# New per-engine orders for a chunked recurrence: one table for the steady turns, one for the lead-in, one for the last turns, and a second unit of block copies on ScalarE

**Profile.** The page is one execution under the profiler, slowest core; times in us unless marked ns, Lnnn a source line. Parts: engine busy times, 40 slices in busy tenths (PEclk is TensorE's granted clock), DMA queues, the critical chain, the costliest instruction groups (busy, mean ns, idle before and its releaser), DMA issues. The chain is left out here.

```text
span 1063.8 us, 21591 instructions
## 1 busy us (share of the span) xinstructions
PE 1004.1 (94%) x8760; PEld 845.9 (80%) x8760; DVE 525.7 (49%) x844; ACT 417.7 (39%) x960; POOL 246.9 (23%) x397
## 2 busy tenths in 40 slices
PE   6658999999999988999999999999989999999998
PEld 4547888888887867888888888888868888888886
DVE  7797788878753345533233232423336343343332
ACT  3325777777777634322222222222233211122111
POOL 5737878787864000000000000000000000000000
PEclk7655999999999999999999999999999999999999
DMA  7722555565334335300003000000004000000000
GB/s 188 183 68 64 133 147 147 136 149 137 96 75 125 93 88 171 102 1 30 1 1 87 1 1 1 0 0 0 0 0 114 25 1 26 1 25 25 0 25 25
DMA packets 53248, 66.23 MB, mean 62 GB/s; under 512 B 19944, under 2 KB 40680, under 8 KB 53160
## 3 DMA queue, kind: packets, MB, share of 16 engines
q1 hardware_dynamic: 53160, 65.00, 23.4%
HBM read 57.12 MB, written 7.86 MB: 61 GB/s over the span
## 5 line engine op out<-in xcount | busy, mean ns | idle before, releaser
L1319 DVE TENSOR_TENSOR hid<-gate,gbank 128x512 f32<-128x512 f32 x72 | 49.5, 687 | 199.1 <-ACT gate L1259 199.1
L1259 ACT ACTIVATE gate<-gbank 128x512 f32<-128x512 f32 x72 | 43.0, 598 | 224.3 <-PE gbank L1029 224.3
L1029 PE MATMUL mbank<-x_hi,w_hi 128*128 128x512 f32 x270 | 105.4, 390 | 0.0
L1029 PE MATMUL mbank<-x_hi,w_lo 128*128 128x512 f32 x270 | 105.1, 389 | 0.0
L1535 DVE TENSOR_TENSOR hid<-hid,mbank 128x512 f32<-128x512 f32 x72 | 49.5, 687 | 95.2 <-PE mbank L1029 92.1
L406 POOL TENSOR_TENSOR inv_step<-lab 128x150 f32<-128x150 f32 (+14 forms) x125 | 84.2, 673 | 36.6 <-DVE lab L414 27.2
L414 POOL TENSOR_TENSOR lab<-lab,inv_step 128x150 f32<-128x150 f32 (+14 forms) x125 | 86.2, 690 | 9.8
L1206 PE MATMUL gbank<-h_hi,o_hi 128*128 128x512 f32 x216 | 84.6, 391 | 4.2 <-DVE h_lo L1325 4.2
L1029 PE MATMUL gbank<-x_hi,g_hi 128*128 128x512 f32 x216 | 85.4, 395 | 1.9 <-PEq L166 1.9
L1029 PE MATMUL gbank<-x_hi,g_lo 128*128 128x512 f32 x216 | 85.0, 394 | 0.0
L1206 PE MATMUL gbank<-h_lo,o_hi 128*128 128x512 f32 x216 | 84.3, 390 | 0.0
(11 more groups left out here) (142 smaller groups left out, 2133.6 us busy)
## 6 DMA issues: line engine op xcount, KB each, us to landing
lent_w<-kb_in SPq DMA_DIRECT2D x12, 720.0 KB, 7.5
r_m<-rm_in SPq DMA_DIRECT2D x24, 360.0 KB, 3.9
lent_x<-w_in SPq DMA_DIRECT2D x10, 742.5 KB, 6.9
a_t<-a_in SPq DMA_DIRECT2D x12, 360.0 KB, 4.3
r_t<-r_in SPq DMA_DIRECT2D x11, 360.0 KB, 8.0
vu_rows<-v_in SPq DMA_DIRECT2D x24, 160.0 KB, 6.7
out<-o_sb SPq DMA_DIRECT2D x6, 640.0 KB, 3.2
x<-y_t SPq DMA_DIRECT2D x48, 60.0 KB, 3.7
```

What stands on the lines that cost most here:

```text
L1029: last = mm(out, w, x, start=n == 0, stop=n == len(seq) - 1)
L1259: nc.scalar.activation(gate[:, m % 2, :], p_gate[m % 2][:, :], ACT.Sigmoid).then_inc(gate_done, 1)
L1319: nc.vector.tensor_tensor(hid[:, m % 2, :], gate[:, m % 2, :], p_val[m % 2][:, :], op=ALU.mult).then_inc(hid_done, 1)
```

**Old kernel.**

- median of 3 runs: 1066.7 us (1065.67 to 1068.16)
- the profiled execution, its own time: 1065.62 us
- its span in the profile: 1063.8 us
- PE (TensorE) busy: 1004.1 us, 94%
- DVE (VectorE) busy: 525.7 us, 49%
- ACT (ScalarE) busy: 417.7 us, 39%
- POOL (GpSimd) busy: 246.9 us, 23%
- first matmul of the first feed-forward layer: 394.2 us
- GpSimd's first and last solve step: 84.7 and 332.0 us
- granted TensorE clock, 60 to 100 us: 0.50
- granted TensorE clock, 120 to 350 us: 1.00

**Reference program.**

```python
for t in range(S):                       # S = 768, 32 heads (batch 4 x 8) of 40 features
    y[:, :, t] = einsum('bhd,bhde->bhe', rt, state)
    Sa = einsum('bhde,bhe->bhd', state, at)
    state = state * wt[:, :, None, :] - einsum('bhd,bhe->bhde', Sa, bt) + einsum('bhd,bhe->bhde', vt, kt)
x = y.transpose(0, 2, 1, 3).reshape(3072, 320)
x = (1 / (1 + exp(-(x @ w_gate))) * (x @ w_val)) @ w_out             # d_ff 1536
out = maximum(maximum(x @ w1, x @ w2), x @ w3) @ w_out2              # d_ff 768
```

**Change tried.**

`TURN` and `LEAD` get other orders. The turns from 9 on no longer use `TURN` but a table of their own, `TAIL`, in which every piece is written with its pair. `LAB_ACT` goes from (5,) to (3, 5): ScalarE copies units 3 and 5, GpSimd units 0, 1, 2 and 4. The first loads are queued in another order. GpSimd's `solve` gets a wait for its own earlier copies. Nothing else is computed, and no piece changes in size.

```diff
+TAIL_FROM = 9
 TURN = {
     "PE": """
-    vx.0 ga.0 ga.1 vx.1 vt.0 ga.2 ga.3 t1.0 ga.4 ga.5 ty.2 t1.1 low.0 vt.1 vx.2 gr.0 kb.0 gr.1 low.1 vt.2 t2.0 t1.2
-    gr.2 ts.0 y.0 ts.1 inc.0 ty.0 gr.3 kb.1 t2.1 low.2 ts.2 y.1 gr.4 gr.5 ty.1 inc.1 t2.2 kb.2 y.2 inc.2
+    vx.0 ts.0 ty.2 ga.0 ga.1 vx.1 ga.2 ga.3 t1.0 ga.4 ga.5 vt.0 low.0 vx.2 kb.0 t2.0 t1.1 gr.0 vt.1 inc.0 kb.1 gr.1
+    low.1 t1.2 vt.2 gr.2 y.0 ts.1 gr.3 ty.0 t2.1 low.2 gr.4 ts.2 y.1 gr.5 ty.1 inc.1 kb.2 t2.2 y.2 inc.2
     """,
     "DVE": """
-    mask_a.0 mask_a.1 scan.0 mask_a.2 mask_a.3 mask_a.4 mask_a.5 scale_y.2 lab.0 first.0 first.1 mask_r.0 mask_r.1 head.0
-    scan.1 decay.0 mask_r.2 scale_y.0 head.2 mask_r.3 head.1 next.0 scale_a.0 scale_kb.0 head.3 mask_r.4 mask_r.5 scale_y.1 next.1
-    scale_kb.1 next.2 inv.0
+    mask_a.0 mask_a.1 scan.0 mask_a.2 mask_a.3 scale_y.2 mask_a.4 mask_a.5 scan.1 lab.0 first.0 first.1 mask_r.0
+    mask_r.1 decay.0 mask_r.2 mask_r.3 scale_y.0 scale_a.0 next.0 mask_r.4 mask_r.5 scale_y.1 next.1 scale_kb.0
+    next.2 scale_kb.1 inv.0
     """,
     "ACT": """
-    dm.0 b.0 am.2 b.1 vu.0 u1.0 lab.5 low.0 vu.1 u1.1 b.2 kb.0 vu.2 u2.0 low.1 u1.2 state.0 y.0 head.0 state.1 kb.1
-    state.2 low.2 u2.1 y.1 dm.1 u2.2 dm.2 am.0 kb.2 am.1 y.2
+    b.0 state.0 dm.0 am.2 b.1 u1.0 lab.3 lab.5 vu.0 low.0 b.2 kb.0 u2.0 vu.1 u1.1 kb.1 vu.2 u1.2 y.0 low.1 state.1
+    dm.1 u2.1 state.2 y.1 low.2 dm.2 kb.2 u2.2 am.0 y.2 am.1
     """,
     "POOL": """
-    lab.0 lab.1 lab.2 lab.3 lab.4 solve.0
+    lab.0 lab.1 lab.2 lab.4 solve.0
     """,
 }
 LEAD = {
...
     "ACT": """
-    kb.0.0 am.0.0 am.0.1 am.0.2 kb.0.1 am.1.0 dm.0.0 am.1.1 am.1.2 lab.0.5 lab.1.5 kb.0.2 kb.1.0 b.0.0 kb.1.1
+    am.0.0 am.0.1 kb.0.0 kb.0.1 am.0.2 am.1.0 lab.0.3 lab.0.5 am.1.1 am.1.2 am.2.0 lab.1.3 lab.1.5 am.2.1 kb.0.2
...
     "POOL": """
-    scale_kb.1.0 lab.0.0 scale_a.1.0 scale_kb.1.1 lab.0.1 lab.0.2 lab.0.3 lab.0.4 scale_kb.2.0 lab.1.0 lab.1.1
+    lab.0.0 lab.0.1 scale_kb.1.0 scale_a.1.0 scale_kb.1.1 lab.0.2 lab.0.4 lab.1.0 scale_kb.2.0 lab.1.1 scale_a.2.0
...
+TAIL = {
+    "PE": """
+    ty.7.2 vt.8.0 vx.9.0 vx.9.1 vt.8.1 vx.9.2 gr.8.0 t1.9.0 ts.9.0 gr.8.1 low.9.0 t1.9.1 gr.8.2 ts.9.1 y.8.0 t1.9.2
+    t2.9.0 low.9.1 ty.8.0 vt.8.2 gr.8.3 inc.9.0 gr.8.4 vt.9.0 gr.8.5 low.9.2 t2.9.1 y.8.1 ts.9.2 t2.9.2 ty.8.1
...
+    "DVE": """
+    mask_r.8.0 mask_r.8.1 scale_y.7.2 mask_r.8.2 mask_r.8.3 next.9.0 scale_y.8.0 mask_r.8.4 mask_r.8.5 scale_y.8.1
...
 }
@@ def steps(engine, turn):
+    if turn >= TAIL_FROM:
+        if turn == TAIL_FROM:
+            for word in TAIL[engine].split():
+                name, k, x = word.split(".")
+                yield name, int(k), int(x)
+        return
...
-LAB_ACT = (5,)
+LAB_ACT = (3, 5)
@@ sync: the first loads
             load_w(1)
+            load_w(2)
             load_kb(1)
             load_a(1)
-            load_w(2)
-            load_rm(0, 0)
+            load_r(1)
+            load_a(2)
             load_kb(2)
             load_w(3)
             load_v(0)
-            load_a(2)
...
@@ gpsimd
                     elif name == "solve":
                         pool.wait_ge(labt_done, k // 2 + 1)
                         pool.wait_ge(solve_v, N_DVE * (k // 2))
+                        pool.wait_ge(lab_kept_p, kept)
```

More of the change, by code:

```diff
@@ L69 @@
     "PE": """
[L70 to L73, removed]
+    ga.0.0 ga.0.1 ga.0.2 kb.0.0 kb.0.1 ga.0.3 ga.0.4 ga.0.5 kb.0.2 ga.1.0 ga.1.1 ga.1.2 ga.1.3 ga.1.4 ga.1.5 ga.2.0
+    ga.2.1 kb.1.0 kb.1.1 kb.1.2 kb.2.0 ga.2.2 vx.0.0 ga.2.3 ga.2.4 vx.0.1 ga.2.5 kb.2.1 ga.3.0 ga.3.1 ga.3.2 ga.3.3
+    ga.3.4 kb.2.2 vx.0.2 ga.3.5 kb.3.0 kb.3.1 kb.3.2 t1.0.0 t1.0.1 low.0.0 t1.0.2 low.0.1 low.0.2 t2.0.0 inc.0.0
+    t2.0.1 inc.0.1 t2.0.2 inc.0.2
     """,
     "DVE": """
[L76 to L79, removed]
+    scan.0.0 scan.0.1 decay.0.0 scale_kb.0.0 scale_a.0.0 scale_kb.0.1 scan.1.0 mask_a.0.0 scan.1.1 mask_a.0.1
+    mask_a.0.2 decay.1.0 mask_a.0.3 scan.2.0 mask_a.0.4 scan.2.1 mask_a.0.5 mask_a.1.0 mask_a.1.1 decay.2.0
+    mask_a.1.2 mask_a.1.3 scan.3.0 mask_a.1.4 mask_a.1.5 scan.3.1 lab.0.0 decay.3.0 solve.0.0 mask_a.2.0 solve.0.1
+    mask_a.2.1 solve.0.2 mask_a.2.2 solve.0.3 mask_a.2.3 solve.0.4 mask_a.2.4 solve.0.5 mask_a.2.5 mask_a.3.0
     solve.0.6 mask_a.3.1 solve.0.7 mask_a.3.2 solve.0.8 mask_a.3.3 solve.0.9 mask_a.3.4 mask_a.3.5 inv.0.0 lab.2.0
-    first.2.0 first.2.1 scan.4.0 scan.4.1 next.0.0 decay.4.0 next.0.1 scale_a.4.0 scale_kb.4.0 scale_kb.4.1
+    first.2.0 first.2.1 scan.4.0 scan.4.1 next.0.0 decay.4.0 next.0.1 scale_kb.4.0 scale_a.4.0 scale_kb.4.1
     next.0.2
@@ L84 @@
     "ACT": """
-    kb.0.0 am.0.0 am.0.1 am.0.2 kb.0.1 am.1.0 dm.0.0 am.1.1 am.1.2 lab.0.5 lab.1.5 kb.0.2 kb.1.0 b.0.0 kb.1.1
-    kb.1.2 am.2.0 am.2.1 dm.0.1 am.2.2 kb.2.0 am.3.0 lab.2.5 b.0.1 kb.2.1 am.3.1 am.3.2 b.0.2 kb.2.2 lab.3.5 u1.0.0
-    kb.3.0 u1.0.1 u1.0.2 low.0.0 u2.0.0 low.0.1 u2.0.1 kb.3.1 low.0.2 u2.0.2 am.4.0 am.4.1 kb.3.2 dm.0.2
+    am.0.0 am.0.1 kb.0.0 kb.0.1 am.0.2 am.1.0 lab.0.3 lab.0.5 am.1.1 am.1.2 am.2.0 lab.1.3 lab.1.5 am.2.1 kb.0.2
+    kb.1.0 kb.1.1 am.2.2 kb.1.2 lab.2.3 kb.2.0 am.3.0 dm.0.0 kb.2.1 dm.0.1 am.3.1 b.0.0 am.3.2 lab.2.5 lab.3.3
@@ L88 @@
+    kb.2.2 b.0.1 kb.3.0 b.0.2 kb.3.1 lab.3.5 u1.0.0 u1.0.1 low.0.0 u1.0.2 low.0.1 u2.0.0 u2.0.1 dm.0.2 kb.3.2
+    low.0.2 u2.0.2 am.4.0 am.4.1
     """,
     "POOL": """
-    scale_kb.1.0 lab.0.0 scale_a.1.0 scale_kb.1.1 lab.0.1 lab.0.2 lab.0.3 lab.0.4 scale_kb.2.0 lab.1.0 lab.1.1
-    scale_kb.2.1 lab.1.2 lab.1.3 lab.1.4 scale_a.2.0 lab.2.0 scale_kb.3.0 lab.2.1 lab.2.2 scale_a.3.0 scale_kb.3.1
-    lab.2.3 lab.2.4 lab.3.0 lab.3.1 lab.3.2 lab.3.3 lab.3.4 solve.2.0
+    lab.0.0 lab.0.1 scale_kb.1.0 scale_a.1.0 scale_kb.1.1 lab.0.2 lab.0.4 lab.1.0 scale_kb.2.0 lab.1.1 scale_a.2.0
@@ new lines @@
+    scale_kb.2.1 lab.1.2 lab.1.4 scale_kb.3.0 lab.2.0 lab.2.1 lab.2.2 scale_kb.3.1 scale_a.3.0 lab.2.4 lab.3.0
+    lab.3.1 lab.3.2 lab.3.4 solve.2.0
+    """,
+}
+TAIL = {
+    "PE": """
+    ty.7.2 vt.8.0 vx.9.0 vx.9.1 vt.8.1 vx.9.2 gr.8.0 t1.9.0 ts.9.0 gr.8.1 low.9.0 t1.9.1 gr.8.2 ts.9.1 y.8.0 t1.9.2
+    t2.9.0 low.9.1 ty.8.0 vt.8.2 gr.8.3 inc.9.0 gr.8.4 vt.9.0 gr.8.5 low.9.2 t2.9.1 y.8.1 ts.9.2 t2.9.2 ty.8.1
+    vt.9.1 inc.9.1 y.8.2 vx.10.0 gr.9.0 ts.10.0 ty.8.2 inc.9.2 gr.9.1 vx.10.1 y.9.0 gr.9.2 vt.9.2 ty.9.0 t1.10.0
+    vx.10.2 t1.10.1 low.10.0 gr.9.3 ts.10.1 gr.9.4 t1.10.2 low.10.1 t2.10.0 y.9.1 inc.10.0 ts.10.2 t2.10.1 low.10.2
+    gr.9.5 vt.10.0 ty.9.1 inc.10.1 vx.11.0 t2.10.2 vx.11.1 y.9.2 t1.11.0 ts.11.0 gr.10.0 inc.10.2 vt.10.1 ty.9.2
+    gr.10.1 ts.11.1 vx.11.2 t1.11.1 low.11.0 y.10.0 gr.10.2 vt.10.2 gr.10.3 ty.10.0 t1.11.2 t2.11.0 low.11.1
+    gr.10.4 y.10.1 gr.10.5 ts.11.2 ty.10.1 t2.11.1 low.11.2 vt.11.0 y.10.2 vt.11.1 gr.11.0 gr.11.1 ty.10.2 t2.11.2
+    gr.11.2 y.11.0 gr.11.3 ty.11.0 vt.11.2 y.11.1 gr.11.4 ty.11.1 gr.11.5 y.11.2 ty.11.2
+    """,
+    "DVE": """
+    mask_r.8.0 mask_r.8.1 scale_y.7.2 mask_r.8.2 mask_r.8.3 next.9.0 scale_y.8.0 mask_r.8.4 mask_r.8.5 scale_y.8.1
+    next.9.1 scale_y.8.2 next.9.2 mask_r.9.0 mask_r.9.1 inv.10.0 mask_r.9.2 mask_r.9.3 scale_y.9.0 mask_r.9.4
+    next.10.0 next.10.1 scale_y.9.1 mask_r.9.5 next.10.2 scale_y.9.2 mask_r.10.0 mask_r.10.1 mask_r.10.2
+    mask_r.10.3 scale_y.10.0 mask_r.10.4 mask_r.10.5 scale_y.10.1 mask_r.11.0 mask_r.11.1 head.0.0 scale_y.10.2 mask_r.11.2
+    mask_r.11.3 head.0.1 scale_y.11.0 head.0.2 head.0.3 mask_r.11.4 scale_y.11.1 mask_r.11.5 scale_y.11.2
+    """,
+    "ACT": """
+    dm.9.0 dm.9.1 vu.8.0 b.9.0 b.9.1 vu.8.1 u1.9.0 state.9.0 low.9.0 b.9.2 u1.9.1 state.9.1 y.8.0 u2.9.0 vu.8.2
+    u1.9.2 low.9.1 vu.9.0 low.9.2 u2.9.1 y.8.1 state.9.2 vu.9.1 dm.9.2 dm.10.0 y.8.2 u2.9.2 b.10.0 state.10.0
+    b.10.1 y.9.0 dm.10.1 u1.10.0 vu.9.2 b.10.2 low.10.0 u1.10.1 state.10.1 u2.10.0 low.10.1 y.9.1 u1.10.2
+    state.10.2 u2.10.1 low.10.2 dm.10.2 u2.10.2 b.11.0 b.11.1 vu.10.0 u1.11.0 y.9.2 state.11.0 vu.10.1 state.11.1
+    b.11.2 low.11.0 u1.11.1 y.10.0 vu.10.2 u2.11.0 low.11.1 u1.11.2 y.10.1 state.11.2 u2.11.1 vu.11.0 low.11.2
+    vu.11.1 y.10.2 u2.11.2 y.11.0 vu.11.2 head.0.0 y.11.1 y.11.2
+    """,
+    "POOL": """
@@ L369, in _ @@
             load_v(0)
-            load_a(2)
+            load_a(3)
+            load_kb(3)
+            load_a(4)
             load_v(1)
-            load_kb(3)
+            load_v(2)
+            load_rm(0, 0)
+            load_kb(4)
             load_rm(0, 1)
             load_w(4)
[L375 to L379, removed]
             for k in range(PAIRS - 2):
@@ L851, in _ @@
                         part = (C - 2) // SOLVE_PARTS
-                        solve_block(dve, nc.vector, 2 * part * x + 1 if x else 0, solve_0, 1 + part * x, 1 + part * x + part)
+                        solve_block(dve, nc.vector, 2 * part * x + 1 if x else 0, solve_0,
+                                    1 + part * x, 1 + part * x + part)
                     elif name == "first":
                         if x == 0:
```

(5 more changed lines are left out.)

**Predicted.** The prediction took GpSimd's round over two steady turns as the tightest bound, with TensorE at 97% limiting the gain. Unit 3 us, last turns 4 and lead-in 1 sum to 8 us, giving 1058.5 us, within 1045 to 1070.

**Outcome.** Faster: a run takes 0.5% less time than it did.

| | before | after |
|---|---|---|
| median, 6 runs each | 1066.62 us | 1060.78 us |
| ratio of the two, with its 95% interval | | 0.995 (0.9929 to 0.9971) |
| the profiled execution: own time, span | 1065.62, 1063.8 | 1059.37, 1057.7 |
| GpSimd's round of two turns, from one solve start to the next | 54.0 and 54.1 | 53.0 and 53.1 |
| of it: solve, copies, wait for VectorE | 39.7, 9.4, 5.0 | 37.6, 10.4, 5.0 |

The change made the kernel 0.5% faster. The two traces differ by 6.1 us, in rounded parts: about 0.5 us by pair 1, 2.1 us in the six steady turns (161.6 to 159.5), 0.8 us in the turn of pair 8 (27.0 to 26.1), 0.2 us in the last turns, 2.7 us after the recurrence. A single trace is a weak witness for parts this small: runs of one kernel on one chip spread over 2 to 9 us.

The account below looks back on a forecast made before the run.

Parts of the forecast that it names:

- GpSimd's round is the tightest: Steady turns: GpSimd's copies, the wait for VectorE and the solve bound two turns; in 120 us GpSimd is busy 99.
- TensorE at 97% won't let all of it through: Steady turns: TensorE, busy 58.2 of 60 us, lets through only part of the at most 8 us from the moved unit.
- The unit, 3 us: Steady turns: moving one unit's two copies to ScalarE takes 0.9 us a turn from GpSimd's round; 3 us gained.
- The last turns, 4 us: Last turns of the recurrence: orders made for them gain 1 us in each of four, 4 us.
- The lead-in, 1 us: Lead-in: earlier loads and copies on ScalarE cut its 14 us wait for GpSimd's scaled a; 1 us gained.
- The way to the other side: Recurrence: VectorE's scan before the transpose, and moved matmul waits, add 5 us, to 1072 us; slower by over 0.2%: chance 0.20.

**Why the prediction was right in its time and wrong in its terms.**

**The main cause.** The kernel became 0.5% faster (1060.8 for 1066.6 us) above all because one unit of block copies went from GpSimd to ScalarE. Moved alone, with every order left as it was, it gave a ratio of 0.9972 (0.9952 to 0.9992). The whole change with this unit given back to GpSimd gave 1.0016 (0.9998 to 1.0034), no gain at all. The way it acts goes through TensorE: in six steady turns TensorE is busy for 156.7 us before and 156.3 after, and its gaps went from 4.9 to 3.2 us. With the unit moved alone the gaps are 3.9 us; four traces of kernels with the unit moved and the new steady order have 3.1 to 3.6 us, two of the kernel before 4.9 and 5.3 us. How such a gap arises is read from the waits and not tested by itself: GpSimd copies late, VectorE waits with its transpose, and then masks late the gram block that TensorE needs.

**That GpSimd's round is the tightest.** At most before the change, and only just: of the 1.3 us that four copies fewer take from GpSimd's work in a round, 0.5 us came through with the unit moved alone (54.1 to 53.5 us). After the change, eight solve steps fewer (3.7 us a round) left the round at 53.1 us, and GpSimd waited 4.0 us a round for masks. Taking 12 small matmuls a turn from TensorE as well made the round 1.0 us shorter, but over five turns only 2.3 us came through of 4.8 us less TensorE work, and the rest came back as gaps. So TensorE's work is about half of the bound, and the other half was not found. "TensorE at 97% won't let all of it through" was the right part of that step.

**The unit, 3 us.** Right in size, and in the wait that it named, VectorE's for the copies (2.0 to 0.9 us in two rounds of the changed kernel): alone the unit measured 2.2 us by the medians (1062.96 for 1065.15 us) and 3.0 by the ratio, with an interval of 0.9 to 5.1.

**The last turns, 4 us.** This step failed. It took the steady turn for 24 us and the last ones for hardly shorter; by the state updates the steady turn is 26.9 us and the last ones 22.2. It also took VectorE's and GpSimd's idleness for room, where TensorE was busy 9.3 of 10 us. And it had no term for the loads. The table of the last turns gave nothing in the two traces: from pair 8's last state update to the next layer's first matmul, 78.3 us with it and 78.4 without. The timed runs put it at 0.995 of the kernel before with the table and 0.997 without, with overlapping intervals. The table does close TensorE's gaps up to 340 us, but then TensorE runs into a load of `r_m` (an input of the gram product) queued behind the next layer's inputs. It stands idle for 2.4 us, and the clock falls to a mean of 0.65 in the 10 us from 350 us on. With that load and what goes with it issued ahead of the inputs, the stretch took 73.4 us, and the kernel ran at 0.9891 of the one before (0.9862 to 0.9919). So the table with the loads moved was worth about 5 us, near the 4 forecast, and this change didn't get it. The loads were not moved without the table; there TensorE had no such wait for `r_m`, so little of the 5 us should be theirs alone, but that is argued.

**The lead-in, 1 us.** Nothing: with the old lead-in and load order the kernel measured 0.9952 of the one before, with the new one 0.995. ScalarE's wait for inputs scaled by GpSimd did shrink, from 14.1 to 10.1 us, but 11.9 us of waiting for VectorE's scaling came in.

**The way to the other side.** The scan of 1.8 us ahead of the transpose was feared to cost 5 us. The traces show no cost: put back behind the masks, it made the six turns 162.1 us long instead of 159.5 and the gaps 4.8 us instead of 3.2. The timed ratio, 0.9967 (0.9939 to 0.9994), points the same way, but its interval overlaps that of the change. Why is not shown. The likely reasons are that the masks behind the transpose are not held up by the scan, and that a part of it fills time in which VectorE would wait for the copies (1.5 us in two transposes with the scan put back, 0.9 with it in the new place).

**What was not foreseen.** 2.7 us of the 6.1 between the two traces lie behind the recurrence, about 1.1 us in the wait for the first product of the next layer and 1.5 us in a fall of TensorE's clock. Both traces of the kernel before show that fall, the one after does not, and two of eight kernels with a part of the change or more do. Its cause was not settled. The short wait does not belong to the change: it was 3.2 us in the first trace of the kernel before and 2.1 after, but 1.8 us in the second trace of the kernel before. So the time, 5.8 us faster where the sum had 8, came close to the forecast partly by luck: a term left out made up for two that gave nothing. How the last 0.2% divide between the new orders, the table and this fall is below what the timed runs resolve, and the traces are no finer: the six turns take 160.5 us with the unit moved alone and 159.5 to 160.6 in four kernels with the new steady order. (The terms 3, 4 and 1 give 1058.7 us from 1066.7; the prediction wrote 1058.5.)

**What to carry to other kernels.**

When four engines are all busy for nearly 80% of a turn or more, ask of each how long it may be late before TensorE notices: shortening one is worth only the gaps that it takes from TensorE, and cutting its work as a trial tells whether it is the bound. In such a trial look at the gaps as well as at the time: here half of the work cut from TensorE came back as gaps. Before orders for the last turns are made, look at the queue of loads too: one small load behind the next stage's inputs cost 4.9 us, as much as the new order had to give.

**What the runs showed of the hardware.**

GpSimd's steps stretch beside VectorE's scan. The kernel before, timeline of VectorE and of GpSimd (start, duration):
```profile
211.07 1.80 DVE L734 TENSOR_TENSOR_SCAN prod<-lent_x,restart 120x792 f32<-120x792 f32 x1
```
```profile
210.54 0.62 POOL L406 TENSOR_TENSOR inv_step<-lab 128x240 f32<-128x240 f32 x1
211.23 2.08 POOL L414 TENSOR_TENSOR lab<-lab,inv_step 128x240 f32<-128x240 f32 x1
...
214.09 0.69 POOL L414 TENSOR_TENSOR lab<-lab,inv_step 128x240 f32<-128x240 f32 x1
```
The same step takes 2.08 us beside a scan of 1.80 us and 0.69 us otherwise; a scan costs GpSimd 1.4 us. The Trainium skill, page "SBUF — State Buffer", section "SBUF: two separate sides", says that a VectorE operation with two SBUF inputs and a GpSimd operation that reads SBUF exclude each other for a whole instruction. The trace agrees nearly: GpSimd's step starts 0.16 us after the scan and ends 0.44 us after it, where a step that began only then would need 0.69 us. Moving the scan moved a part of this cost within GpSimd's round: with the scan ahead of the transpose the solve took 37.6 us and the 16 copies 9.6, with it back behind the masks 38.1 and 8.1 to 8.3. The rest of the way from 39.7 us of solve, which the kernel with the unit moved alone has, comes with the other new orders.

A gap of about 2 us on TensorE can cost more than itself. Behind one of 2.4 us, for a load that landed 4.9 us after its issue, the granted clock was 0.65 in the mean of the 10 us from 350 us on, so most of these were at 1.2 GHz. With that load and its companions issued earlier the gap and the fall were gone, and the stretch was 4.9 us shorter, twice the gap. A gap does not always do this: before the next layer's first output product TensorE waited 2.1 us after the change and 1.8 us in the second trace of the kernel before, and only the latter shows the fall behind it.
